# Token tiles kept in SBUF, four weight slots, results stored in sorted order, and the seam to the dense block interleaved

## The edit

The sorted token tiles are all gathered straight into `xt`, which now holds 25 tiles; `passing`, `last_row` and `xs` are gone. Four slots hold the weights instead of five; the last half of the dense block goes to an area (`w_last`) that overlays tiles of `xt` already used. The high part of half n+1 is asked for, both parts of it and after the wait for its slot, before the subtractions of half n. The results of the experts are stored without padding, so that `ys` is 2304 rows sorted by expert; the dense block works through them in that order, with plain loads. Each token's number and gate are written by GpSimd into `tags` at its sorted row, two scatters after each half; the gate is applied where the result is copied out of PSUM, and GpSimd scatters each result tile to its rows of `out`. The first three dense tiles are loaded and turned between the last experts' matmuls, and the first dense step (`maxout(0, 0)`) runs ahead of the last `expert_down`.

```diff
+    SLOTS = 4
+    OS = 3
...
+                w_last = f("w_last", [P, 2, HC], F32R)
+                yg = f("yg", [P, G3, D])
+                yh0 = f("yh0", [P, KD, GT], F32R)
+                yl0 = f("yl0", [P, KD, GT], F32R)
...
-            xt = m("xt", [P, XR, D])
+            xt = m("xt", [P, TILES, D])
...
+        LATE = 2 * E + FM // 2 - 1
+        LATE_TILES = 2 * HC // D
+
+        def half(n, level):
+
+            return w_last[:, level, :] if n == LATE else w[:, n % SLOTS, level, :]
...
-            def pass_on(first, last, tiles):
-                for t in range(max(first, last - 4), last):
-                    sp.wait_ge(passed_in[t % 4], 16 * ((t - XR) // 4 + 1))
-                sp.dma_start(xs[first * P:last * P, :].rearrange("(t p) n -> p t n", p=P), tiles
-                             ).then_inc(sorted_in, 16)
-
-            for c in range(NS):
+            for c in range(WC):
                 stage_raw(3, c, 1)
-            pass_on(XR, 2 * XR, passing[:, 0:XR, :])
-            for c in range(NS, WC):
-                stage_raw(3, c, 1)
-            pass_on(2 * XR, 3 * XR, passing[:, XR:2 * XR, :])
-            pass_on(3 * XR, TILES, last_row[:, :, :])
...
-            def store(t, i):
-                sp.wait_ge(o_out, t + 1)
-                sp.dma_start(out[ds(t * P, P), :], os_[:, i % 2, :]).then_inc(stored[i % 2], 16)
-
-            with sp.Fori(0, GROUPS // 2) as g2:
-                for i in range(2 * G3):
-                    store(g2 * (2 * G3) + i, i)
-            for i in range(2):
-                sp.wait_ge(stored[i], 16 * T // 2)
+            sp.wait_ge(tagged_in, 16 * T)
+            sp.dma_start(tag_s[:, :, :], tags.rearrange("(t p) c -> p t c", p=P)).then_inc(tag_in, 16)
+            for t in range(G3, T):
+                sp.wait_ge(ys_in, 16 * min(t + E, TILES))
+                sp.wait_ge(yt_turned, t - G3 + 1)
+                sp.dma_start(yg[:, t % G3, :], ys[t * P:(t + 1) * P, :]).then_inc(y_in[t % G3], 16)
+            for i in range(OS):
+                sp.wait_ge(stored[i], 16 * T // OS)
...
+            def slot_wait(m):
+
+                if m == LATE:
+                    pool.wait_ge(xt_turned, LATE_TILES)
+                elif m >= SLOTS:
                     earlier, k = divmod(m - SLOTS, 2)
                     tiles = pool.value_load(table[0:1, DONE + earlier:DONE + earlier + 1], min_val=1,
                                             max_val=TILES + 1)
                     pool.wait_ge((w1_used, w2_used)[k], tiles)
                     pool.sem_inc(slot_free, 1)
-                into = w[:, half(m), HI, :]
-                for i in range(2):
-                    if m >= 2 * E:
-                        cols = slice(i * HC // 2, (i + 1) * HC // 2)
-                        pool.dma_start(into[:, cols], wx[m - 2 * E, :, cols]).then_inc(hi_in[m % 2][i], 16)
-                    else:
-                        rows = into.rearrange("p (a n) -> p a n", n=(FF, D)[m % 2])
-                        src = (w1, w2)[m % 2][ds(expert, 1)].rearrange("e (a p) n -> (e p) a n", p=P)
-                        h = rows.shape[1] // 2
-                        pool.dma_start(rows[:, i * h:(i + 1) * h, :], src[:, i * h:(i + 1) * h, :]
-                                       ).then_inc(hi_in[m % 2][i], 16)
+
+            def weight_high(m, i, expert=None):
...
-            def gather_tile(t):
-
-                if t < XR:
-                    into, arrived = xt[:, t, :], xt_in[t]
-                else:
-                    into = passing[:, t - XR, :] if t < 3 * XR else last_row[:, 0, :]
-                    arrived = passed_in[t % 4]
-                nc.gpsimd.indirect_dma_start(
-                    out=into, out_offset=None, in_=xd[:, :],
-                    in_offset=bass.IndirectOffsetOnAxis(ap=source[:, t:t + 1].bitcast(U32), axis=0),
-                    bounds_check=N - 1, oob_is_err=False).then_inc(arrived, 16)
-
             def gather_tiles(first, last):
                 for t in range(first, last):
-                    early = t - 4
-                    if 0 <= early < XR:
-                        pool.wait_ge(xt_in[early], 16)
-                    elif early >= XR:
-                        pool.wait_ge(passed_in[early % 4], 16 * ((early - XR) // 4 + 1))
-                    gather_tile(t)
+                    if t >= 4:
+                        pool.wait_ge(xt_in[t % 4], 16 * (t // 4))
+                    nc.gpsimd.indirect_dma_start(
+                        out=xt[:, t, :], out_offset=None, in_=xd[:, :],
+                        in_offset=bass.IndirectOffsetOnAxis(ap=source[:, t:t + 1].bitcast(U32), axis=0),
+                        bounds_check=N - 1, oob_is_err=False).then_inc(xt_in[t % 4], 16)
+
+            def tag_tokens(t):
+                if t:
+                    pool.wait_ge(tagged_in, 16 * t)
+                nc.gpsimd.indirect_dma_start(
+                    out=tags[:, :], out_offset=bass.IndirectOffsetOnAxis(ap=pos[:, t:t + 1].bitcast(U32), axis=0),
+                    in_=tagged[:, t, :], in_offset=None, bounds_check=N - 1, oob_is_err=False
+                    ).then_inc(tagged_in, 16)
...
-            gather_tiles(0, XR)
+            gather_tiles(0, TA)
             pool.wait_ge(table_set, 1)
             pool.wait_ge(source_set, 2)
-            weight_high(3, 1)
-            gather_tiles(XR, 2 * XR)
+            for part in range(2):
+                weight_high(3, part, 1)
             for c in range(WC):
                 weight_low(3, c)
-            gather_tiles(2 * XR, TILES)
+            gather_tiles(TA, TILES)
+            pool.wait_ge(tags_set, 1)
             expert = order_expert(2)
-            pool.wait_ge(sorted_in, 48)
-            weight_high(4, expert)
-            for n in range(5, HALVES + 1):
-                if n < 2 * E:
-                    if n % 2 == 0:
-                        expert = order_expert(n // 2)
-                    weight_high(n, expert)
-                elif n < HALVES:
-                    weight_high(n)
+            slot_wait(SLOTS)
+            for part in range(2):
+                weight_high(SLOTS, part, expert)
+            for n in range(SLOTS, HALVES):
+                if n + 1 < HALVES:
+                    if n + 1 < 2 * E and (n + 1) % 2 == 0:
+                        expert = order_expert((n + 1) // 2)
+                    slot_wait(n + 1)
+                    for part in range(2):
+                        weight_high(n + 1, part, expert)
                 for c in range(WC):
-                    weight_low(n - 1, c)
-
-
-            pool.wait_ge(ys_in, 16 * TILES)
-            pool.wait_ge(w2_used, TILES + 1)
+                    weight_low(n, c)
+                for t in range(2 * (n - 6), 2 * (n - 5)):
+                    if t in range(T):
+                        tag_tokens(t)
+
+
             for t in range(T):
-                if t >= G3:
-                    pool.wait_ge(yt_turned, t - G3 + 1)
+                pool.wait_ge(o_out, t + 1)
+                if t:
+                    pool.wait_ge(stored[(t - 1) % OS], 16 * ((t - 1) // OS + 1))
                 nc.gpsimd.indirect_dma_start(
-                    out=yg[:, t % G3, :], out_offset=None, in_=ys[:, :],
-                    in_offset=bass.IndirectOffsetOnAxis(ap=pos[:, t:t + 1].bitcast(U32), axis=0),
-                    bounds_check=TILES * P - 1, oob_is_err=False).then_inc(gathered[t % G3], 16)
+                    out=out[:, :],
+                    out_offset=bass.IndirectOffsetOnAxis(ap=tag_s[:, t, 0:1].bitcast(U32), axis=0),
+                    in_=os_[:, t % OS, :], in_offset=None, bounds_check=N - 1, oob_is_err=False
+                    ).then_inc(stored[t % OS], 16)
...
+                if first_group and fm == 0:
+                    pe.wait_ge(hid_relu, 2 * TILES)
+                    pe.wait_ge(y_lo, G3)
...
+            turn_tile(0)
+            pe.wait_ge(order_set, 1)
+            for t in range(TILES):
+                expert_up(t)
+                if t + 1 < TILES:
+                    turn_tile(t + 1)
+                else:
+                    turn_y(1, 1, 16, False)
+                if t == 0:
+                    invert(1)
+                else:
+                    expert_down(t - 1)
+                if t == TILES - 1:
+                    turn_y(2, 2, 16, False)
+                turn_hidden(t)
+                if t == TILES - 2:
+                    turn_y(0, 0, 16, True)
+
+
+            maxout(0, 0, 0, True)
+            expert_down(TILES - 1)
...
             def store_tile(t):
+                row = act.value_load(table[0:1, START + t:START + t + 1], min_val=0, max_val=(TILES - 1) * P)
                 act.wait_ge(y_out, t + 1)
-                act.dma_start(ys[t * P:(t + 1) * P, :], yo[:, :]).then_inc(ys_in, 16)
-
-            def load_tile(t):
-                act.wait_ge(xt_turned, t - XR + 1)
-                act.wait_ge(sorted_in, 48)
```

(227 more changed lines are left out.)

41 lines of the change are left out of this document (17 added, 24 removed).

## The program it belongs to

```python
def phi(x):
    proj = einsum('bhsd,df->bhsf', x, w_phi)
    proj = proj - max(abs(proj), axis=-1, keepdims=True)
    return concatenate([exp(proj), exp(-proj)], axis=-1)
q_p, k_p = phi(q), phi(k)                       # q, k, v: (4, 8, 576, 64), w_phi: (64, 128)
num = einsum('bhsf,bhfd->bhsd', q_p, einsum('bhsf,bhsd->bhfd', k_p, v))
x = num / (einsum('bhsf,bhf->bhs', q_p, k_p.sum(2)) + 1e-6)     # -> (2304, 512)

logits = normalised(x) @ normalised(expert_emb).T / tau         # 8 experts
expert_idx = argmax(logits, axis=1)
gate_w = softmax(logits)[arange(N), expert_idx]
for e in range(8):                              # w1: (8, 512, 1024), w2: (8, 1024, 512)
    mask = expert_idx == e
    out[mask] = gate_w[mask, None] * (maximum(x[mask] @ w1[e], 0) @ w2[e])

h = maximum(maximum(out @ w1, out @ w2), out @ w3)              # (512, 768) each
result = h @ w_out                                              # (768, 512)
```

## Baseline

| what | value |
| --- | --- |
| time, median of 3 runs | 910.05 us (908.4 to 917.31) |
| the profiled execution: its time, its span | 908.8 us, 907.1 us |
| TensorE matmul busy | 840.6 us, 93% |
| VectorE, ScalarE, GpSimd busy | 298.3, 251.3, 314.1 us (33%, 28%, 35%) |
| granted TensorE clock, mean | 0.962 of full speed |
| the clock in 290 to 300 us, in 300 to 310 us, in 560 to 600 us | 0.50, 0.65, 0.79 |
| GpSimd's subtractions for the low weights (L441) | 152 of 1290 ns |
| turns of token tiles (L719) start at | 311.25, 323.54, 335.80, 348.07 us |
| one such turn at full clock, one turn at low clock (L782) | 0.44 us, 1.09 us |
| GpSimd's wait for the slot of half 3 (second matrix of expert 1) ends | 354.89 us |
| issue to landing, median: `w<-w` 1 MB, `stage<-w` 256 KB | 8.5 us, 4.9 us |
| issue to landing: `out<-os_` (store), `yg<-ys,pos` (indirect) | 2.0 us, 3.4 us |
| GpSimd's time for one indirect transfer | 1.0 us |
| DMA share of busy time, 400 to 440 us | 0.97 (303 GB/s) |

### One profiled run, no edit

How to read it: one execution, slowest core, us unless ns; L and a number is a source line. 1 busy time by engine, 2 the same in 40 slices (tenths; PEclk the granted TensorE clock), 3 DMA queues, 4 the chain that set the end, 5 groups by cost and what they waited for, 6 DMA issues and landing times.

```text
span 907.1 us, 14519 instructions
## 1 busy us (share of the span) xinstructions
PE 840.6 (93%) x5141; PEld 768.3 (85%) x5141; DVE 298.3 (33%) x649; ACT 251.3 (28%) x495; POOL 314.1 (35%) x303
## 2 busy tenths in 40 slices
PE   7999999996694699799999999579999999999998
PEld 6999999996483588678888888479999999999997
DVE  5444567888420122212221222122122221313121
ACT  6665555554220122112221222012121111112111
POOL 4453324431456386676675672110000010100000
PEclk9999999998698799989999999879999999999999
DMA  4753535442385999989898771110101010010000
GB/s 132 237 160 93 173 105 179 160 141 93 107 282 181 359 329 307 306 264 348 256 308 295 251 251 45 54 40 24 47 24 42 18 35 35 13 45 0 35 1 35
DMA packets 71293, 131.70 MB, mean 145 GB/s; under 512 B 8960, under 2 KB 21504, under 8 KB 70464
## 3 DMA queue, kind: packets, MB, share of 16 engines
q1 hardware_dynamic: 47936, 68.60, 23.4%
q0 software_dynamic: 17248, 51.25, 17.7%
q10 hardware_dynamic: 6048, 11.01, 3.4%
HBM read 110.40 MB, written 20.45 MB: 144 GB/s over the span
## 4 chain that ended last, share of the span: by engine, by line
PE 80%; DMA 8%; POOL 4%; DVE 4%; issue 2%; ACT 1%; SPq 1%; POOLq 0%; ACTq 0%; DVEq 0%
PE up L797 8%; PE up L798 8%; PE up L799 8%; PE kv L600 6%; PE nd L652 5%; PE hp L735 4%; PE hp L736 4%; PE hp L737 4%; PE yp L757 4%; PE yp L759 4%; PE yp L758 4%; DMA stage<-w 4%; POOL w L441 2%; PE pj L575 2%; PE ht L745 2%
## 5 line engine op out<-in xcount | busy, mean ns | idle before, releaser
L441 POOL TENSOR_TENSOR w<-stage,w 128x512 fp32r<-128x512 f32 x152 | 192.5, 1290 | 122.2 <-DMA stage<-w 109.4
L797 PE MATMUL up<-yh,w 128*128 128x384 f32 x432 | 146.2, 338 | 1.4 <-DVE yl L1283 1.4
L798 PE MATMUL up<-yl,w 128*128 128x384 f32 x432 | 145.1, 336 | 0.0
L799 PE MATMUL up<-yh,w 128*128 128x384 f32 x432 | 145.0, 336 | 0.0
L550 POOL DMA_INDIRECT yg<-ys,pos x18 | 19.2, 1065 | 224.1 <-PE yt L782 176.7
L735 PE MATMUL hp<-w,xh 128*128 x200 | 83.1, 415 | 9.1 <-POOL w L441 6.9
L797 PEld LDWEIGHTS up<-yh,w 128*128 128x128 f32 x432 | 81.7, 189 | 2.0 <-DVE yl L1283 1.8
L757 PE MATMUL yp<-w,hh 128*128 x200 | 80.4, 402 | 1.9 <-DVE hl L1249 1.9
L798 PEld LDWEIGHTS up<-yl,w 128*128 128x128 f32 x432 | 81.7, 189 | 0.2
L799 PEld LDWEIGHTS up<-yh,w 128*128 128x128 f32 x432 | 81.6, 189 | 0.0
L736 PE MATMUL hp<-w,xl 128*128 x200 | 80.5, 402 | 0.0
(11 more groups left out here) (188 smaller groups left out, 1428.3 us busy)
## 6 DMA issues: line engine op xcount, KB each, us to landing
w<-w POOLq DMA_DIRECT2D x32, 1024.0 KB, 8.5
stage<-w SPq DMA_DIRECT2D x128, 256.0 KB, 4.9
ys<-yo ACTq DMA_DIRECT2D x25, 256.0 KB, 4.7
w<-wx POOLq DMA_DIRECT2D x6, 1024.0 KB, 7.3
stage<-wx SPq DMA_DIRECT2D x24, 256.0 KB, 4.0
kr<-kx SPq DMA_DIRECT2D x24, 192.0 KB, 3.2
vs<-v SPq DMA_DIRECT2D x24, 192.0 KB, 2.7
qr<-qx SPq DMA_DIRECT2D x18, 256.0 KB, 3.0
```

The source lines that it names most:

```text
L441: nc.gpsimd.tensor_tensor(w[:, half(m), LO, cols], stage[:, q % NS, :], w[:, half(m), HI, cols], ALU.subtract).then_inc(w_low, 1)
L797: nc.tensor.matmul(into, up_weight(HI, fm, k, j), yh[:, odd, k, :], start=k == 0, stop=False)
L798: nc.tensor.matmul(into, up_weight(HI, fm, k, j), yl[:, odd, k, :], start=False, stop=False)
L799: last = nc.tensor.matmul(into, up_weight(LO, fm, k, j), yh[:, odd, k, :], start=False, stop=k == KD - 1)
```

## Measured

Run time went up by 0.92%.

The changed kernel took 920.26 us (median of 12 runs, 916.4 to 925.39) against 912.37 us of the kernel before, run beside it: ratio 1.0092, 95% interval 1.0066 to 1.0118. It is slower by about 8 us where 888.5 us had been forecast. The profiled execution took 922.43 us, its span is 920.8 us; the one before took 908.8 us, span 907.1 us.

A forecast was written before the change was run, and what follows sets the result against it. TensorE was taken as busy 93% of the span, so only its idle stretches and the ends could move. Expert stage, seam and end summed as 910 - 5 - 19 + 2.5 = 888 us; expected 888.5 us, 879 to 900.

The forecast's parts named there:

- hold: Experts after expert 4: three or more tiles (37 us) against two weight halves (31 us), so no weight waits.
- the way to a slower kernel: Four slots and tag scatters between subtractions: six 5 us weight waits, expert 4 no earlier, about 920 us; slower 0.03.
- The wait removed: Expert stage: TensorE's 19.0 us idle for the sorted copy goes; weight waits leave about 5 of some 23 us.
- The seam: Between expert and dense stage: early loads, interleaved turns and a dense step ahead of the last projection gain 19 us.
- The end: End of kernel: GpSimd's scatter (1.0 plus 3.4 us) replaces a store landing in 2.0 us; about 2.5 us lost.

## Afterwards

### Why the prediction was wrong

The forecast was 888.5 us (879 to 900), some 22 us faster than before. Measured were 920.26 us against 912.37 us before, 8 us slower.

**The main cause: GpSimd waited for each tag scatter to land, in the middle of the chain that makes the weights.** Two small scatters, each of 128 tokens' numbers and gates, were put behind each of nine half matrices (halves 6 to 14), and the second of a pair waited for the first, 35.8 us in nine waits. With the two further issues of 1.0 us each, a half took 22.2 us (nine halves from 338.31 to 538.30 us) where it had taken 16.3 us (five halves from 337.21 to 418.74 us of the kernel before); 16.3 + 2 x 1.0 of issue + 4.0 of waiting (35.8 / 9) is 22.3. When the only edit was that a scatter waits for the landing of the one four before it, with all eighteen still made, the kernel took 894.75 us, ratio 0.9819 to the kernel before in place of 1.0092. This one wait cost 25 us, and it turned the sign: with it out of the way the change is faster.

The Trainium skill has a figure that bears on the wait, in "DMA: Bandwidth & Descriptors", section "Anatomy of one DMA — SWDGE (gpsimd) path": a fixed cost of about 2.0 us stands on every transfer, however small, and most of it is the confirmation that the data has landed. The trace agrees that a tiny transfer takes microseconds, not in the size, and cannot show what the time goes to: scatters of 128 rows of 8 bytes, 1 KB in all, took 3.0 to 5.7 us from issue to landing, 4.4 us in the median, with the weights' transfers in flight beside them. The same page, in "Rules for kernel authors", advises to issue early and wait late.

**The step that failed.** The forecast took the time of a half from the kernel before (15.7 us), added nothing for the scatters, and so had both the start of expert 4 and the later experts wrong. Up to expert 4 it counted three halves of 15.7 us, 47 us, from 334 us on; they took 57.8 us (338.31 to 396.11 us), and 51.8 us with the scatters overlapped. For the later experts it set 37 us of matmuls (three tiles) against two halves of 31 us and let them "hold". With two halves of 44 us the margin is negative for three tiles. Behind expert 4's start TensorE waited 12.6 us for weights, where the kernel before does not wait for any, and the rest of the loss, 5 us, goes with a lower clock behind these waits: the stretch from expert 4 to the dense block took 205.1 us, and 187.5 us with the scatters overlapped, a difference of 17.6 us. In the changed kernel the granted clock was 0.91 of full speed in 500 to 520 us and 0.83 in 540 to 560 us, with the scatters overlapped 1.00 in both stretches. The mechanism had been named as the way to a slower kernel, with about 920 us, but was given a chance of 3%. That this number was met is in part luck: it stood for six waits of 5 us behind an unmoved expert 4, and measured were five waits of 12.6 us in all, 5 us at a lower clock, expert 4 5.0 us later, and an end 2.7 us dearer than forecast. The code of the scatter shows the wait, and its price could have been estimated from the 3.4 us that an indirect transfer took before: 2.4 us of waiting behind the 1.0 us of issue makes a half 16.3 + 2.0 + 2.4 = 20.7 us and two halves 41 us, more than the 37 us of three tiles.

**The wait removed, and what took its place.** The forecast said that 19.0 us of waiting for the sorted copy would go and that waits for weights would return most of it, with expert 4 about 145 us behind the first tile. This was right in kind. It was 149.7 us before and 154.7 us after; with the scatters overlapped 148.3 us. So even then 1.4 us were kept, not 5: TensorE waited 25.4 us for weights in two places where it had waited 19.0 us for the sorted copy and 6.9 us for weights before. A half took 18.7 us then, not 15.7, as two scatters are still issued in each. How much the smaller number of slots adds in the changed kernel was not measured; its waits for slots there are 10.1 us in all. The kernel before, with four slots used in place of five and nothing else changed, took 935.41 us: 16.2 us more up to expert 4, as GpSimd waited 14.9 us for the slot of half 6 before it subtracted for half 5, and 6.6 us more from there to the dense block, whose gathers stood behind the late last half.

**The seam.** The forecast of 19 us was right in its sum. From expert 4 to the last result copy the kernel before took 210.4 + 307.1 = 517.5 us; the changed kernel with the scatters overlapped took 187.5 + 311.0 = 498.5 us, 19.0 us less. The turns of the first dense tiles run at 0.60 us between matmuls, and not at 1.09 us with waits of 7.7, 2.3 and 1.5 us before them. About 16 us of it are TensorE's idle stretch and 1.7 us the dense block's matmuls at a higher clock (307.1 us against 311.0 - 5.6); about 1 us lies in the expert tiles, and its cause was not looked for. The forecast had left out a wait of 0.62 us before the dense block. In the changed kernel as it stands, 17.6 of these 19.0 us were given back to the weights.

**The end.** A loss of 2.5 us was forecast from the scatter's issue and landing (1.0 + 3.4 us) against the store's landing (2.0 us), and this term was too small: it was 5.2 us, 8.4 us from the last copy to the end, against 3.2. With plain stores in place of the scatter (rows left in sorted order) the kernel took 915.02 us, and that stretch 3.3 us. Up to the landing the scatter loses less than forecast: an estimate from the start of the last copy, with the medians from issue to landing, is 4.2 us (913.90 + 2.7 - 912.43) against 2.8 us before (904.65 + 2.0 - 903.89). The term left out comes after the last landing: SyncE waits another 3.8 us at the end of the program where it waits 0.2 us with plain stores. The profile names TensorE's queue for it, which had long been done. Whether the scatter itself or GpSimd's being at work so late holds the end was not settled.

Added up from the profiled executions: the stretch to expert 4 +5.0 us, the seam -19.0 us, waits for weights behind expert 4 +17.6 us, the end +5.2 us, together +8.8 us, against +7.9 us of the medians.

### What to carry to other kernels

Where small transfers of one queue wait for each other's landing, the issuing engine stands idle each time: here 2.7 to 5.4 us, 4.0 us in the mean, for 1 KB each. Where such an engine also feeds the critical chain, put them on several semaphores in turn and wait for all once, at the user. When a change puts new work between the steps of a chain that has only a small margin, work out the chain's new period first, in full, with the issue and the landing waits in it. Nothing of the landing wait was hidden here: after it the first four subtractions, as many as there are stage buffers, ran without a wait, and the later ones of the half waited for DMA again (3.96 us in the half from 380.31 us), as in the kernel before. A slot less in a ring of buffers should be priced wherever the ring, or work queued behind it, can hold the critical chain: in the kernel before 16.2 us in the stretch to expert 4 and 6.6 us at the gathers of the dense block.

### What the runs showed of the hardware that was not expected

Between 10 and 22 us of the execution, sixteen of the small key-value matmuls took 3.51 us in the changed kernel's profile, and 1.90 us later in the same profile:

```profile
15.98 3.51 PE L599 MATMUL kv<-vs,kp 128*128 128x65 f32 x16
...
23.95 1.90 PE L599 MATMUL kv<-vs,kp 128*128 128x65 f32 x16
```

The kernel before had 1.90 us already here:

```profile
13.65 1.90 PE L600 MATMUL kv<-vs,kp 128*128 128x65 f32 x16
```

TensorE had worked since 6.3 us in both. The view by stretches gives a granted clock of 1.00 for 10 to 22 us in both, but that is no reading: the clock records kept in the traces begin only with the rise to full speed, at 22.3 us in the changed kernel and at 10.1 us in the kernel before, and a stretch without a record counts as 1.00. The slow matmuls, 1.85 times as long, end with that rise, which fits the lower of the two levels, 1.2 GHz. The kernel before with four slots rose at 22.1 us, the changed one with plain stores at 10.3 us, and with the tag scatters overlapped at 11.6 us; the late rise makes the first expert tile start up to 5 us later. The Trainium skill, in "TensorE: Matmul & The Clock Gate", section "Part 1: The HAM clock gate (the "warmup" mystery)", says that the count of slow matmuls at the start of one kernel varies from run to run; this case agrees, with 10 and 22 us. Ahead of the first clock record, the pace of equal matmuls is the safer reading.

A program that ended in a scatter by GpSimd stood 3.8 us in SyncE's last wait, and one that ended in SyncE's stores 0.2 us, in both after SyncE had seen the last result land.
